# Moving the side units of a three-bank PSUM ring to other steps of an attention loop, and reading them first on VectorE

**Trace summary.** How to read it: one execution, slowest core, us unless ns; L and a number is a source line. 1 busy time by engine, 2 the same in 40 slices (tenths; PEclk the granted TensorE clock), 3 DMA queues, 4 the chain that set the end, 5 groups by cost and what they waited for, 6 DMA issues and landing times.

```text
span 895.0 us, 13061 instructions
## 1 busy us (share of the span) xinstructions
PE 825.9 (92%) x4656; PEld 769.1 (86%) x4656; DVE 526.6 (59%) x766; ACT 387.0 (43%) x673; POOL 311.1 (35%) x188
## 2 busy tenths in 40 slices
PE   4887978878787889999999999999999999999998
PEld 3776867777676789999998988989999999888987
DVE  3777868778787858888005334336888601534333
ACT  2676857668586733443213222223443322322222
POOL 3303324043241125445443322324445534322321
PEclk8799999999999999999999999999999999999999
DMA  9736254262533001221212122114221121222111
GB/s 205 150 82 140 62 126 113 54 144 51 137 80 81 1 14 57 70 62 38 71 57 91 47 70 70 47 58 141 70 69 43 53 70 59 71 70 70 47 59 71
DMA packets 99666, 68.76 MB, mean 77 GB/s; under 512 B 31920, under 2 KB 87728, under 8 KB 99632
## 3 DMA queue, kind: packets, MB, share of 16 engines
q1 hardware_dynamic: 97824, 67.34, 28.4%
q10 hardware_dynamic: 1808, 0.98, 0.5%
HBM read 45.10 MB, written 3.15 MB: 54 GB/s over the span
## 4 chain that ended last, share of the span: by engine, by line
PE 76%; ACT 8%; DVE 6%; SPq 4%; issue 2%; DMA 2%; POOL 1%; DVEq 0%; POOLq 0%
PE psum L1016 21%; PE psum L1018 21%; PE psum L1017 21%; PE psum L894 7%; SPq L261 4%; ACT pt_hi L504 4%; ACT prob L530 3%; PE psum L969 3%; DVE negmax L679 2%; DVE pt_lo L672 1%; PE psum L948 1%; PE psum L945 1%; DMA kb<-tk_lo 1%; DVE bits L707 1%; POOL tk_lo L401 1%
## 5 line engine op out<-in xcount | busy, mean ns | idle before, releaser
L454 POOL TENSOR_TENSOR w_lo<-w_raw,w_hi 128x1024 fp32r<-128x1024 f32 x74 | 177.4, 2398 | 267.4 <-ACT w_hi L554 267.3
L1016 PE MATMUL psum<-x_hi,w_hi 128*128 128x384 f32 x640 | 214.7, 335 | 1.7 <-DVE gf L842 1.7
L1018 PE MATMUL psum<-x_hi,w_lo 128*128 128x384 f32 x640 | 214.2, 335 | 0.0
L1017 PE MATMUL psum<-x_lo,w_hi 128*128 128x384 f32 x640 | 213.9, 334 | 0.0
L554 ACT ACTIVATE w_hi<-w_raw 128x1024 fp32r<-128x1024 f32 x74 | 78.4, 1060 | 176.7 <-PE psum L1018 173.1
L813 DVE RECIPROCAL expg<-expg 128x768 f32<-128x768 f32 x24 | 118.9, 4953 | 40.0 <-ACT expg L591 40.0
L672 DVE TENSOR_TENSOR pt_lo<-psum,pt_hi 128x384 fp32r<-128x384 f32 x192 | 98.4, 553 | 61.2 <-ACT pt_hi L504 59.4
L1016 PEld LDWEIGHTS psum<-x_hi,w_hi 128*128 128x128 f32 x640 | 120.1, 188 | 4.4 <-issue 2.3
L1017 PEld LDWEIGHTS psum<-x_lo,w_hi 128*128 128x128 f32 x640 | 120.2, 188 | 1.3
L1018 PEld LDWEIGHTS psum<-x_hi,w_lo 128*128 128x128 f32 x640 | 120.1, 188 | 0.0
L504 ACT ACTIVATE pt_hi<-psum 128x384 fp32r<-128x384 f32 x192 | 84.0, 488 | 81.9 <-PE psum L894 79.8
(11 more groups left out here) (93 smaller groups left out, 1231.1 us busy)
## 6 DMA issues: line engine op xcount, KB each, us to landing
w_raw<-moe_w_in SPq DMA_DIRECT2D x30, 256.0 KB, 2.8
w_raw<-moe_w_out SPq DMA_DIRECT2D x30, 256.0 KB, 2.9
w_raw<-moe_w_gate SPq DMA_DIRECT2D x24, 256.0 KB, 3.0
w_raw<-moe_w_val SPq DMA_DIRECT2D x24, 256.0 KB, 3.4
w_raw<-moe_w_out SPq DMA_DIRECT2D x32, 192.0 KB, 2.6
ka<-tk_hi SPq DMA_DIRECT2D x30, 192.0 KB
raw_k<-k SPq DMA_DIRECT2D x16, 192.0 KB, 3.8
raw_v<-v SPq DMA_DIRECT2D x8, 384.0 KB, 3.2
```

The costliest lines, as they stand in the source:

```text
L454: nc.gpsimd.tensor_tensor(w_lo[:, slot, :], w_raw[:, slot, :], w_hi[:, slot, :].bitcast(fp32), ALU.subtract).then_inc(wlo_ok, 1)
L1016: nc.tensor.matmul(dst, ah, bh, start=first and n == 0, stop=False)
L1017: nc.tensor.matmul(dst, ah, bl, start=False, stop=False)
L1018: ins = nc.tensor.matmul(dst, al, bh, start=False, stop=last and n == len(pairs) - 1)
```

**Old kernel.**

| | before |
|---|---|
| time, median of 3 runs | 896.62 us (896.3 to 897.57) |
| profiled execution: its own time | 896.75 us |
| profiled execution: span in the trace | 895.0 us |
| first turning of probabilities, first turning of the next pair's q | 21.9 us, 26.6 us |
| last turning of probabilities | 315.5 us |
| busy in the span: TensorE, VectorE, ScalarE | 825.9, 526.6, 387.0 us |
| VectorE from 100 to 300 us: low part of P (L672), row maximum (L679), row bias (L687) | 553, 948, 220 ns each |
| VectorE there: o_sum (L718), b unit (L707), R unit (L729) | 553, 669, 548 ns each |
| from 160 to 190 us: TensorE, VectorE, ScalarE busy | 24.86, 25.64, 22.31 of 30 us |

**Reference program.**

```python
batch, n_heads, seq, head_dim = (2, 8, 768, 64)      # proj: (64, 6)
...
q_bits = (np.einsum('bhsd,dk->bhsk', q, proj) > 0).astype(np.int64)
k_bits = (np.einsum('bhsd,dk->bhsk', k, proj) > 0).astype(np.int64)
...
mask = q_bucket[:, :, :, None] == k_bucket[:, :, None, :]
scores = scale * np.matmul(q, k.transpose(0, 1, 3, 2))
scores = np.where(mask, scores, -1000000000.0)
scores = scores - np.max(scores, axis=-1, keepdims=True)
attn = np.exp(scores)
attn = attn / (np.sum(attn, axis=-1, keepdims=True) + 1e-09)
return np.matmul(attn, v).astype(np.float32)
...
x = np.ascontiguousarray(attn_out.transpose(0, 2, 1, 3)).reshape(B * S, H * D)
x = _moe_ref(x=x, **moe_kwargs)                      # silu(x @ w_gate) * (x @ w_val) @ w_out
return _moe2_ref(x=x, **moe2_kwargs)                 # (leaky relu of x @ w_in) @ w_out
```

**Change tried.** The side units get other steps: k to steps 0 and 1 (it had 2 and 3), R to 3 and 7 (4 and 7), b to 4 and 6 (5 and 6), and q, now of the pair after the next, to 9 and 10 (it was the next pair's, in 0 and 1). VectorE reads a b or R unit at the beginning of its next step, ahead of the low parts of P, and not behind the row maximum. The q of pair 1 is turned before the first scores, and its load is issued before the first heads are placed. GpSimd's split of q and the order of the loads and placements on the sync engine follow the new order.

```diff
--- before.py
+++ after.py
@@ -42,19 +42,23 @@
 
 
 
-EXTRAS = {0: (("q", 0, 1),), 1: (("q", 1, 1),), 2: (("k", 0, 1),), 3: (("k", 1, 1),),
-          4: (("R", 0, -1),), 5: (("b", 0, 1),), 6: (("b", 1, 1),), 7: (("R", 1, -1),)}
+
+EXTRAS = {0: ("k", 0, 1), 1: ("k", 1, 1), 3: ("R", 0, -1), 4: ("b", 0, 1),
+          6: ("b", 1, 1), 7: ("R", 1, -1), 9: ("q", 0, 2), 10: ("q", 1, 2)}
 
 
 def extras(g):
 
     p, s = divmod(g, STEPS)
-    return [(kind, p + ahead, hf) for kind, hf, ahead in EXTRAS.get(s, ()) if 0 <= p + ahead < PAIRS]
+    if s not in EXTRAS:
+        return []
+    kind, hf, ahead = EXTRAS[s]
+    return [(kind, p + ahead, hf)] if 0 <= p + ahead < PAIRS else []
 
 
 
 FIRST = [(kind, hf) for hf in range(2) for kind in ("q", "k")]
-FIRST_UNITS = [("b", 0, hf) for hf in range(2)]
+FIRST_UNITS = [("b", 0, 0), ("b", 0, 1), ("q", 1, 0), ("q", 1, 1)]
 LAST_UNITS = [("R", PAIRS - 1, hf) for hf in range(2)]
 
 
@@ -294,13 +298,6 @@
                 move(qb[D:D + 2 * BITS, slot, :], bits[at:at + 2 * BITS, :], slot)
                 move(kb[D:D + 2 * BITS, slot, :], bits[D + at:D + at + 2 * BITS, :], slot)
 
-            def place(p):
-                for hd in (2 * p, 2 * p + 1):
-                    place_q(hd)
-                    place_k(hd)
-                for hd in (2 * p, 2 * p + 1):
-                    place_bits(hd)
-
             def weights(b, c, slot, dst_src):
 
                 gc = CHUNKS * b + c
@@ -336,23 +333,30 @@
             load_v(0)
             up(0, 0, 0)
             up(0, 1, 1)
+            load_q(1)
 
             place_q(0)
             place_bits(0)
+            load_k(1)
             place_q(1)
             place_k(1)
             place_bits(1)
-            load_q(1)
-            load_k(1)
             load_v(1)
             sp.dma_start(alpha_c[:, :], alpha.rearrange("(f p) -> p f", p=P),
                          allow_slow_non_contiguous=True).then_inc(alpha_in, 16)
             for p in range(1, PAIRS):
-                if p + 1 < PAIRS:
+                more = p + 1 < PAIRS
+                if more:
                     load_q(p + 1)
+                place_q(2 * p)
+                if more:
                     load_k(p + 1)
-                place(p)
-                if p + 1 < PAIRS:
+                place_k(2 * p)
+                place_q(2 * p + 1)
+                place_k(2 * p + 1)
+                place_bits(2 * p)
+                place_bits(2 * p + 1)
+                if more:
                     load_v(p + 1)
             for b in range(B):
                 odd = CHUNKS * b % 2
@@ -456,9 +460,8 @@
             v_cut(0)
             cut_w_lo(0, 0)
             cut_w_lo(0, 1)
+            q_cut(1)
             for p in range(PAIRS):
-                if p + 1 < PAIRS:
-                    q_cut(p + 1)
                 if p > 0:
                     widen(p - 1)
                 if p + 1 < PAIRS:
@@ -467,6 +470,8 @@
                 if p > 0:
                     for hf in range(2):
                         x_cut(p - 1, hf)
+                if p + 2 < PAIRS:
+                    q_cut(p + 2)
             widen(PAIRS - 1)
             for hf in range(2):
                 x_cut(PAIRS - 1, hf)
@@ -561,6 +566,9 @@
             act.dma_start(ka[0:D, 0, :].bitcast(fp32), tk_hi[0:D, :].bitcast(fp32)).then_inc(head_in[0], 16)
             act.dma_start(ka[D:P, 0, :].bitcast(fp32), tk_hi[0:D, :].bitcast(fp32)).then_inc(head_in[0], 16)
             act.dma_start(kb[0:D, 0, :].bitcast(fp32), tk_lo[0:D, :].bitcast(fp32)).then_inc(head_in[0], 16)
+            for unit in FIRST_UNITS:
+                if unit[0] in ("q", "k"):
+                    read_unit(unit)
             cut_w_hi(0, 0)
             cut_w_hi(0, 1)
             exps(0)
@@ -778,6 +786,9 @@
                 row_max(g)
                 row_bias(g)
             for g in range(TILES):
+                if g > 0:
+                    for unit in extras(g - 1):
+                        other_unit(unit)
                 if g % GROUP == 0 and g >= 2 * GROUP:
                     x_sum(g // GROUP - 2)
                 prob_lo(g, 0)
@@ -786,9 +797,6 @@
                     row_max(g + 2)
                 if g % STEPS == 0 and g > 0:
                     row_sums(g // STEPS - 1)
-                if g > 0:
-                    for unit in extras(g - 1):
-                        other_unit(unit)
                 if g + 2 < TILES:
                     row_bias(g + 2)
                 if g % STEPS == 0 and g > 0:
```

**Predicted.** The prediction took the attention as a chain between three engines, none full, with pairs no shorter than about 32 us. Gains of 7 x 4.4 = 31 us, less 1 to 2 us at the start, gave 866 us, range 857 to 880.

**Effect.** The edit saved 4.6% of the run time.

The changed kernel takes 855.77 us (median of 4 runs, 854.75 to 856.38), the kernel before 896.47 us beside it: a ratio of 0.9541, 95% interval 0.9529 to 0.9552, or 40.7 us less. The spans of the two profiled executions differ as much (895.0 and 854.6 us), and the attention holds all of it: the last exponential starts at 313.90 us before and at 273.48 us after, 40.4 us earlier.

What follows compares the result with a forecast made beforehand.

Steps and rivals of the forecast that it cites:

- the waits for b and R would go: In the attention, TensorE's waits for the banks of b and R units, 37.7 us in all, would be taken away.
- not all of them would come back: In the attention, the time gained would be less than the 37.7 us of TensorE's waits: 4.4 us a pair, 31 us.
- the price of what remains in a pair: In a full attention pair, the time left after the change: 33.0 to 33.5 us, a gain of 4.4 us.
- the steps with side units: In each pair, some 3.4 us for a step with b and 2.8 us with R: 12.4 instead of 17.3 us.
- the floor of "about 32 us" for a pair: VectorE's own work in a pair, summed as 31.9 us: no pair could fall below about 32 us.
- the steps of R, b, b and R: Four steps of a pair, read from the trace as 17.30 us (148.09 to 165.39), over 4.3 us a step.
- The start was charged with 1 to 2 us: Before the first scores and first placement, pair 1's q turning and load would cost 1 to 2 us.
- pair 0 with a gain of 2.2 us: The first attention pair, lacking R or b, would count half of a full pair's 4.4 us gain.
- The turning of pair 1's q ahead of the first scores: At the start, this turning was named with the load before the first placement for a charge of 1 to 2 us.
- pair 7, which has no b: The last attention pair, lacking R or b, would count half of a full pair's 4.4 us gain.
- The strongest way to the other side: New pairs' scores wait 5 us for bits, start loses 3 us more: about 900 us; slower given 0.03.

**Why the prediction was right on the cause and wrong on the size.**

The main cause of the measured outcome, 40.7 us less, is the order in VectorE's queue. In the kernel before, a hash ("b") or inverse-sum ("R") unit lay finished in one of three PSUM banks while VectorE first did two low parts of the next probabilities and a row maximum of 0.95 us; TensorE, which works through the ring in order, waited up to 1.5 us for the bank, four times in a full pair of heads. With only that read moved to the front of VectorE's step, the old kernel took 860.17 us, 36.8 us less than before. With everything else of the change and the late read, it took 891.9 us, 5.1 us less. The two parts add up to 41.9 us and the whole change gave 40.7 us, so they overlap by little more than 1 us.

Point by point:

- That the waits for b and R would go was right: 37.7 us of them before, none after. That not all of them would come back was wrong: the kernel gained 40.7 us, and a full pair 5.94 us (37.59 to 31.65 us) where its four waits had been 5.56 us.
- The step that failed is the price of what remains in a pair, a term of the sum that was too high. The prediction gave a pair 33.0 to 33.5 us and so a gain of 4.4 us; the pair is 31.65 us. The range of 857 to 880 us was missed by 1.2 us at its low end, and the 866 us were 10.2 us too high. Three pieces make the 1.5 us a pair.
- The first is the steps with side units. The prediction took 3.4 us for a step with b and 2.8 us for one with R, 12.4 us for two of each. Measured after the change were 3.11 us for each with b, and 2.74 and 2.48 us for those with R, 11.44 us in all: 0.96 us too much in each pair. A plain step takes 2.48 us, the time of the chain from one exponential to the next: exponential, turning of the first half of the probabilities, two copies by ScalarE. An R unit's three turnings fit beside that chain in the one step; in the other TensorE also waits, up to 0.2 us, for a sum of o. A step with b is as long as TensorE's own work, with projections of 1.05 us. With four of the six projections left out the two steps fell to 2.48 and 2.74 us, the kernel took 848.74 us, and the pair 30.76 us instead of 31.65 us.
- The second is the floor of "about 32 us" for a pair. Because of it 33.0 to 33.5 us were expected, though 12.4 us and the 20.3 us of the eight other steps make only 32.7 us: another 0.5 us. The third, 0.09 us, is that those eight took 20.21 us. The floor was the sum of VectorE's durations, 31.9 us. The measured pair is 31.65 us, below that floor, and VectorE is busy for 29.35 us of it. Two low parts of 0.55 us each together take 1.02 us, and the row maximum starts before the second has ended: consecutive instructions overlap by some 0.08 us in the records, so their durations must not be added.
- The Trainium skill, on the page "Perfetto Trace Analysis", section "Optimizing Scalar/DVE Operations", says of the fixed overhead with which each instruction gets at its data that its profiled latency is about twice the engine-busy time, because the half that is the write acknowledgement overlaps with the next instruction. The trace agrees that records overlap: 29.35 us of busy time stand against 31.9 us of summed durations in one pair. That the overlap is the acknowledgement, no run here shows.
- One reading of the trace was off by a step. The 17.30 us that the prediction took for the steps of R, b, b and R begin at the turning of probabilities in the first b step; they hold b, b, R and the plain step behind, and the first R step took 2.48 us already before the change. With the prediction's own prices the right four steps would come to some 12.1 us and not 12.4 us (3.4 + 3.4 + 2.8 + 2.5).
- The start was charged with 1 to 2 us, and pair 0 with a gain of 2.2 us. The first exponential came 2.34 us later, at 23.10 us instead of 20.76 us. The turning of pair 1's q ahead of the first scores is not what cost it: TensorE still stood 4.79 us after it, waiting for the first bits to be placed, and that placement now goes out behind the load of pair 1's q (whether the load makes all of the 2.34 us was not tried). Pair 0 took 32.85 us instead of 38.15 us, so that pair 1 began 2.96 us earlier (55.95 against 58.91 us). Of these 5.30 us, 2.87 us lie in the last nine steps, for which the 2.2 us were meant, and 2.43 us in the first three, for which the prediction had no term. Before, the load of pair 1's q was issued at 22.4 us behind the placing of the heads, TensorE waited 1.91 us for it, and the second exponential was 5.36 us ahead of the third; after, the load is issued at 8.7 us and that step is 3.65 us. With the early read alone, which leaves this load where it was, the step is 5.72 us. The third step fell from 3.20 to 2.48 us. Its six turnings took 1.49 us before and 0.88 us after: the granted clock was 0.50 of full speed (the level of 1.2 GHz) from 20 to 30 us in both kernels, and from 30 to 35 us it was 0.76 before and 0.95 after, TensorE having been busy for 3.38 us and 5.00 us of the 5 us up to 30 us.
- The sum by stretches, predicted against measured: start and pair 0, 0.7 against 2.96 us; pairs 1 to 6, 6 x 4.4 = 26.4 against 35.27 us (225.51 us before, 190.24 us after); pair 7, which has no b, 2.2 against 2.19 us. The miss is 8.9 us in the six full pairs and 2.3 us at the start; the predicted terms add up to 867.3 us, and the 866 us were already 1.3 us under them.
- The strongest way to the other side, that the first scores of every new pair wait 5 us for the bits to be placed, did not happen. TensorE waited for such a placement once, 4.8 us before the first scores of all, and it had waited 5.15 us there before the change. The old steps with the early read, where the bits come as late, have no such wait in the pairs either.

The last 4.4 us lie between the early read alone (860.17 us) and the whole change. By the starts of the exponentials 1.36 us of them are at the start and in pair 0, and 2.98 us in pairs 1 to 6 (32.21 against 31.65 us in most of them). In the pairs one place makes nearly all of it: with the old steps a b read and the sum of o fall in one step of VectorE, TensorE waits 0.30 us for that sum, and the step takes 3.64 us instead of 3.11 us. The trace shows this; it stays open what each move of a side unit would bring by itself, as none was tried apart.

**What to carry to other kernels.**

When a ring of banks is full, look at where the reader's instruction stands in its queue, not at how busy the reader is: VectorE was busy for 78% of a pair (29.38 of 37.59 us), and moving one read ahead of 2 us of other work gave 36.8 us. Put first in a step what was finished in the step before, if the reader would otherwise wait for this step's data at that moment. And to price what remains, compare in each step the one engine's own work with the chain that leads around to the same point, take unstalled durations for both, and use busy time rather than summed durations as an engine's floor.

The Trainium skill, on the page "Perfetto Trace Analysis", section "Matmuls", advises to rotate independent groups through PSUM banks so that one is evacuated while the next is computed. Both kernels rotate three banks; the trace agrees with the advice only where the evacuation comes early in the reader's queue (37.7 us of waits before, none after).

**What the runs showed of the hardware that was not expected.**

VectorE's instructions, as the profile records them, overlap: two low parts of 0.55 us each are 1.02 us from the first start to the last end, and the durations of one pair add up to 31.9 us where the engine is busy for 29.35 us. A pair of 31.65 us, shorter than that sum, is therefore possible.
